# Small TensorE groups moved beside one another, and all late slots in one loop, in a sparse attention with two layers of experts

## The diff under test

Six things change. In the units, the scores of the next unit follow both halves of the gated step instead of standing between them, and VectorE's masking follows in the same order. In the projection, a tile's logits are computed just ahead of the turn of the next tile, except for the last ones of a run of tiles. In a slot's step, the next slot's rows are turned in the middle of the second layer, just ahead of the hidden rows. TensorE's late slots, the last two included, are one loop. GpSimd looks at the possible slot counts from the highest down, and fills a small tile once before its last scatter. Its gather goes one slot further at the high end, which 13 slots do not reach.

```diff
-                if t < SLOTS - 3:
+                if t < SLOTS - 2:
                     gather(t + 3)
...
-            for t in range(NT - 1, SLOTS):
+            for t in reversed(range(NT - 1, SLOTS)):
                 with pool.If(slots == t + 1):
+
+                    pool.wait_ge(y_done, t + 1)
+                    pool.memset(awake[:, :], 0.0)
                     scatter(t)
...
             for n in range(UPB, UNITS):
                 s = UNIT_STEP + n - UPB
                 half_step(2 * s)
+                half_step(2 * s + 1)
                 if n < UNITS - 1:
                     scores(n + 1)
                 if ("q", n // G + 1) in TURN and n % G == 0:
                     turn_q(n // G + 1)
                 if n == UPB:
                     sum_parts()
-                half_step(2 * s + 1)
                 turn_weights(n)
...
                 half_step(2 * s)
+                if 0 < i < TPB:
+                    logits(i - 1)
                 if i < TPB:
                     turn_x2(i)
                 half_step(2 * s + 1)
-                if i < TPB:
+                if i == TPB - 1:
                     logits(i)
...
-                project(t, ((FT // 3 - 1, lambda: turn_x2(t - 1)), (2 * FT // 3 - 1, lambda: logits(t - 1)),
+                def former():
+                    if t > TPB + 1:
+                        logits(t - 2)
+                    turn_x2(t - 1)
+
+                def latest():
+                    if t == NT - 1:
+                        logits(t - 1)
+
+                project(t, ((FT // 3 - 1, former), (2 * FT // 3 - 1, latest),
...
             def slot_step(t, r_next):
 
+                def turns():
+                    turn_rows(t + 1, r_next)
+                    turn_hidden(t)
+
                 hidden(t)
-                if not (isinstance(t, int) and t == SLOTS - 1):
-                    turn_rows(t + 1, r_next)
-                results(t - 1, between=lambda: turn_hidden(t))
+                results(t - 1, between=turns)
...
-            with pe.Fori(NT // 2, SLOTS // 2 - 1) as j:
+            with pe.Fori(NT // 2, SLOTS // 2) as j:
                 with pe.If(slots > 2 * j):
                     slot_step(2 * j, 1)
                     with pe.If(slots > 2 * j + 1):
                         slot_step(2 * j + 1, 0)
-            with pe.If(slots > SLOTS - 2):
-                slot_step(SLOTS - 2, 1)
-                with pe.If(slots > SLOTS - 1):
-                    slot_step(SLOTS - 1, 0)
             results(last, bank=LAST_Y_B)
...
                 gate(s)
+                gated(s)
                 if n < UNITS - 1:
                     masked(n + 1)
-                gated(s)
```

More of the change, by code:

```diff
@@ L295, in sparse_attention_moe @@
         counts = own("counts", [P, 3], I32)
+        awake = own("awake", [P, 1])
         assert BASE + kept[0] <= 229368, kept[0]
@@ L731, in gather @@
                     pool.wait_ge(xs_turned, t - 1)
+                col = min(t, SLOTS - 1)
                 pool.indirect_dma_start(xs[:, t % 2, :], None, x2_rows,
-                                        bass.IndirectOffsetOnAxis(ap=gidx[:, t:t + 1], axis=0))\
+                                        bass.IndirectOffsetOnAxis(ap=gidx[:, col:col + 1], axis=0))\
                     .then_inc(xs_in[t % 2], 16)
@@ L782, in _ @@
                         pool.wait_ge(y_stored[r], 16 * ((t + 2 - r) // 2))
-                        pool.wait_ge(xs_in[r], 16 * ((min(t + 4, SLOTS) - 1 + r) // 2))
+                        pool.wait_ge(xs_in[r], 16 * ((min(t + 4, SLOTS + 1) - 1 + r) // 2))
         @block.tensor
```

## The program it belongs to

```python
# attention: B=2, H=8, S=768, D=64; block 32, window 16
k_sum = k.reshape(B, H, nb, block, D).max(axis=3)
v_sum = v.reshape(B, H, nb, block, D).mean(axis=3)
scores_l = scale * q @ k.T            # kept where |i - j| < window
scores_s = scale * q @ k_sum.T + log(block)
a = softmax(concat(scores_l, scores_s))
x = a @ concat(v, v_sum)              # then (B*S, H*D) = (1536, 512)
# gated layer, d_ff = 1536
x = (silu(x @ w_gate) * (x @ w_val)) @ w_out
# 8 experts, one per token (argmax), F = 1024
e_idx = argmax(x @ r_gate)
for e in range(8):
    h = maximum(x[e_idx == e] @ w1[e], 0)
    out[e_idx == e] = gate_w * sigmoid(x @ r_scale)[:, e] * (h @ w2[e])
```

## The kernel as it stood

| | |
|---|---|
| median of 3 runs | 579.83 us |
| profiled execution, and its span | 580.75 us, 579.0 us |
| TensorE busy (weight loads) | 562.1 us, 97% (493.1 us) |
| VectorE, ScalarE, GpSimd busy | 226.8, 214.1, 201.8 us |
| chain that ended last, TensorE's share | 92% |
| remainder of the turned rows on GpSimd (L738) | 1.28 us each |
| remainder of half of the hidden rows on GpSimd (L745) | 1.41 us each |
| slots whose first layer was computed | 13 (0 to 12) |

### Its profile

How to read it: one execution, slowest core, us unless ns; L and a number is a source line. 1 busy time by engine, 2 the same in 40 slices (tenths; PEclk the granted TensorE clock), 3 DMA queues, 4 the chain that set the end, 5 groups by cost and what they waited for, 6 DMA issues and landing times.

```text
span 579.0 us, 10000 instructions
## 1 busy us (share of the span) xinstructions
PE 562.1 (97%) x3654; PEld 493.1 (85%) x3655; DVE 226.8 (39%) x444; ACT 214.1 (37%) x398; POOL 201.8 (35%) x171
## 2 busy tenths in 40 slices
PE   8999999999999999999999999999999999999984
PEld 7578989899999888999999988887788888888863
DVE  3695465554447222214623242316758052400000
ACT  5586543554445111222222234240243443344330
POOL 4436342233565200031322307000147545545441
PEclk9999999999999999999999999999999999999997
DMA  9999932211542301012132014301247332211110
GB/s 212 209 224 229 205 82 57 57 38 37 182 121 62 92 36 37 19 38 73 38 91 72 2 58 179 110 18 37 70 166 277 106 109 87 77 36 38 53 40 19
DMA packets 86714, 53.44 MB, mean 92 GB/s; under 512 B 46479, under 2 KB 77199, under 8 KB 86672
## 3 DMA queue, kind: packets, MB, share of 16 engines
q1 hardware_dynamic: 84352, 45.52, 30.1%
q0 software_dynamic: 2320, 7.34, 3.7%
HBM read 46.56 MB, written 6.55 MB: 92 GB/s over the span
## 4 chain that ended last, share of the span: by engine, by line
PE 92%; DVE 3%; issue 1%; DMA 1%; ACT 1%; POOL 0%; SPq 0%; POOLq 0%; DVEq 0%
PE ps L901 12%; PE ps L903 12%; PE ps L902 12%; PE ps L1170 8%; PE ps L1172 8%; PE ps L1171 8%; PE ps L919 6%; PE ps L921 6%; PE ps L920 6%; PE ps L792 2%; PE ps L839 2%; PE ps L1196 2%; PE ps L947 2%; PE ps L815 2%; DVE sc L1602 1%
## 5 line engine op out<-in xcount | busy, mean ns | idle before, releaser
L901 PE MATMUL ps<-xTh,wh 128*128 128x384 f32 x384 | 133.1, 347 | 0.0
L903 PE MATMUL ps<-xTh,wl 128*128 128x384 f32 x384 | 128.9, 336 | 0.0
L902 PE MATMUL ps<-xTl,wh 128*128 128x384 f32 x384 | 128.6, 335 | 0.0
L673 POOL TENSOR_TENSOR wl<-wraw,wh 128x1024 fp32r<-128x1024 f32 x24 | 58.9, 2455 | 176.1 <-ACT wh L1330 176.1
L901 PEld LDWEIGHTS ps<-xTh,wh 128*128 128x128 f32 x384 | 72.2, 188 | 2.1 <-issue 1.1
L902 PEld LDWEIGHTS ps<-xTl,wh 128*128 128x128 f32 x384 | 72.3, 188 | 0.1
L903 PEld LDWEIGHTS ps<-xTh,wl 128*128 128x128 f32 x384 | 72.1, 188 | 0.0
L1343 ACT ACTIVATE th<-ps 128x384 f32<-128x384 f32 x48 | 23.6, 491 | 114.3 <-PE ps L903 114.3
L919 PE MATMUL ps<-woh,ah 128*128 128x512 f32 x144 | 57.4, 398 | 0.6 <-DVE acts L1644 0.6
L1635 DVE SCALAR_TENSOR_TENSOR u<-th,ps 128x384 f32<-128x384 f32 x48 | 26.6, 554 | 76.5 <-ACT th L1343 76.5
L921 PE MATMUL ps<-woh,al 128*128 128x512 f32 x144 | 56.3, 391 | 0.0
(11 more groups left out here) (224 smaller groups left out, 908.7 us busy)
## 6 DMA issues: line engine op xcount, KB each, us to landing
staged<-in_moe_w SPq DMA_DIRECT2D x24, 512.0 KB, 4.2
wraw<-in_moe_w_gate SPq DMA_DIRECT2D x24, 256.0 KB, 3.1
wraw<-in_moe_w_val SPq DMA_DIRECT2D x24, 256.0 KB, 3.5
vw<-in_v SPq DMA_DIRECT2D x20, 192.0 KB, 5.1
kraw<-in_k SPq DMA_DIRECT2D x12, 256.0 KB, 4.9
qraw<-in_q SPq DMA_DIRECT2D x12, 256.0 KB, 5.3
vraw<-in_v SPq DMA_DIRECT2D x6, 512.0 KB, 7.0
woraw<-in_moe_w_out SPq DMA_DIRECT2D x12, 256.0 KB, 5.2
```

What stands on the lines that cost most here:

```text
L673: pool.tensor_tensor(wl[:, r, :, :], wraw[:, r, :, :], wh[:, r, :, :].bitcast(F32), ALU.subtract)\
L901: pe.matmul(o, wh[:, n % 2, part, col], xTh[b][:, t, tok], start=(t == 0), stop=False)
L902: pe.matmul(o, wh[:, n % 2, part, col], xTl[b][:, t, tok], start=False, stop=False)
L903: mm = pe.matmul(o, wl[:, n % 2, part, col], xTh[b][:, t, tok], start=False, stop=(t == KT - 1))
```

## Expected

The prediction took TensorE to bound every stage touched. Its terms, 2.2 us for joins, 0.7 for the pause, 0.8 for the clock and 0.6 for tests, sum to 4.3 us, so 575.5 us, within 572.8 to 578.3 us.

## Timing with the edit

About level: a run takes 0.45% less time than it did.

The changed kernel takes 577.53 us, the median of 7 runs (576.99 to 578.98); the kernel before, run beside it, 580.21 us (579.46 to 581.57, 7 runs). The ratio is 0.9955, 95% interval 0.9940 to 0.9969: faster by 0.45%, some 2.7 us. The profiled execution took 576.99 us, 0.5 us less than the median, and that of the kernel before 580.75 us, 0.5 us more than its own; so the two traces differ by more than the medians.

A forecast was written before the change was run, and what follows sets the result against it.

The forecast's parts named there:

- TensorE bounds the stages: In every stage the change touches, TensorE is busy 562.1 of 579.0 us; time it gives up comes off the end, unless starved.
- About 30 joins at 0.09 us less some double counting, 2.2 us: Units, projection tiles and slots: one return to large products fewer for 11 units, about 9 tiles, 12 slots; 2.7 us, taken as 2.2.
- Rows turned in the middle of the second layer leave 1 us before the next first layer: In each slot's step, the turned rows were claimed to be ready about 1 us before the next first layer, so engines keep up.
- The way in which the prediction could go wrong, 0.4 us of waiting in each of 12 slots: Strongest way to the other side: no slack for turned rows; with a longer last pause 581.5 us; chance of slower 0.06.
- The pause at the end shrinks from 2.19 to 1.4 us: Before the last products: single loop drops a long jump, but GpSimd's remainders and gather leave about 1.4 us; gives back 0.7 us.
- The clock's 1.6 us in half of the cases: After the last pause: some eight products slowed by the fallen clock, 1.6 us, won back in about half the cases, 0.8 us.
- Seven tests fewer behind the last scatter, 0.6 us: End of the span, GpSimd: seven tests of later slot counts now come ahead of the last scatter, saving about 0.6 us.

## Looking back

### Why the prediction was right as a whole and off in its parts

Forecast were 4.3 us less, 575.5 us within 572.8 to 578.3 us, from 579.8 us. Measured are 577.53 us, 2.7 us or 0.45% below the kernel before (ratio 0.9955, interval 0.9940 to 0.9969). The time lies in the range, with the direction right and the size too large by over half. The main cause of the gain is twofold: TensorE's small groups now follow one another in the units and in the router's logits, and the end of the kernel holds less that is neither product nor copy. With scores and logits moved alone, the kernel won 1.3 us in the trace. At the end, the traces show 0.7 us of a pause and 0.9 us of tests won, and a fall of the clock gone that costs 1.6 us and had come in some executions only.

- **TensorE bounds the stages.** Right: the same product starts 0.07 us early after the units and 0.85 us early at slot 0's second layer, and both differences stay as they are through stretches that the change leaves alone.
- **About 30 joins at 0.09 us less some double counting, 2.2 us.** This step failed in size. The price of a return to the large products was read rightly, but a small group that follows another costs more than alone: four row transposes took 0.44 us in front of eight others, 0.35 us by themselves. Eleven moved scores won 0.55 us, 0.05 us each; nine moved logits 0.78 us, 0.09 us each; the joined turns of the slots nothing. So 1.3 us were won where 2.2 us were forecast.
- **Rows turned in the middle of the second layer leave 1 us before the next first layer.** In most slots the 1 us was there, but not in all of them. With the expert's weights being rounded on VectorE at the same time, GpSimd's remainder of these rows took 2.23 us in the changed kernel, and 2.39 us in a kernel with only this part, in place of 1.28 us. Such long remainders are in the trace of the kernel before too (up to 2.19 us), where the earlier turn left room for them. The slots up to the last cost the changed kernel 0.3 us where a gain was forecast. The way in which the prediction could go wrong, 0.4 us of waiting in each of 12 slots, thus came true in one slot, with some 0.27 us. With the rows turned early again and all else changed, the kernel took 576.85 us, 0.9949 of the kernel before, and its trace was 0.5 us shorter over the same stretch; with this part alone the kernel took 580.18 us against 579.40 us. The Trainium skill, in "SBUF — State Buffer", section "SBUF: two separate sides", says that GpSimd and VectorE share a pair of ports and that one holding it, for instance VectorE with two inputs in SBUF, blocks the other for a whole instruction. The trace agrees: VectorE's instruction has two such inputs and took 1.22 us, and GpSimd's took 0.95 to 1.11 us more.
- **The pause at the end shrinks from 2.19 to 1.4 us.** Right: 1.50 us, and the reason too (2.19 less 1.4 us is 0.8 us, though, not the 0.7 us of the sum). The single loop alone brought it to 1.27 us, with as many tests passed as before and one packet of instructions fewer; the changed kernel waits 0.2 us longer, since GpSimd's remainders come later. With the two last slots' code put back into the changed kernel it was 2.16 us. The pause is not the same in every execution: with TensorE's code as before and only GpSimd's tests reordered it was 1.88 us, and with only the slots' turns joined 1.64 us. So the loop's share of the pause is 0.1 to 1.0 us, depending on which two traces are set side by side, and 0.5 us by the executions without a fall of the clock (578.64 us with only the loop changed, 579.12 us before).
- **The clock's 1.6 us in half of the cases.** The size of a fall was right (1.6 us between the medians with and without one). The share, a half, was near by luck: it was put on the changed kernel, as if the kernel before always suffered the fall and the shorter pause spared it in one execution of two. It fell there in 19 of 48 executions whose clock is known (13 of 31 and 6 of 17), so 1.6 us times 0.4, or 0.6 us, is what its disappearance is worth on average. In 25 executions of three kernels with the late slots in one loop (7 of the changed kernel, 12 and 6 of others) it never fell. In the profiled execution of the kernel before it fell and in that of the changed kernel it did not; so the traces differ by 3.8 us and the medians by 2.7 us.
- **Seven tests fewer behind the last scatter, 0.6 us.** Right in kind, and low in size: 0.9 us. It is six tests fewer, 0.15 us each, since the test of 12 slots went from ahead of the scatter to behind it; the prediction had put under 0.1 us on a test. With only these tests reordered the kernel took 578.62 us against 579.67 us. The fill of a small tile ahead of the scatter did nothing: it takes 0.82 us from ScalarE's end to the scatter with it, and without it. The Trainium skill, in "Advanced Engine Details and Errata", section "Control Flow Timing", has about 108 ns for a compare-and-branch; in the trace they follow one another at 0.15 us, which is the price here.
- **Sum, from the traces and the share of falls:** 0.55 + 0.78 - 0.32 + 0.70 + 0.6 + 0.9 = 3.2 us, which the interval of the measurement (1.8 to 3.5 us) holds. It is above the 2.7 us of the medians, and the 0.70 us of the pause are its least firm term: against the shortest pause seen with the code apart, 1.64 us, it would be 0.1 us and the sum 2.6 us.

What stays open: why a pause of about 2 us lets the clock fall in one execution and not in the next. Pauses of 1.64, 1.88 and 2.16 us were seen without a fall, ones of 2.19 and 2.23 us with one, so length alone may or may not decide. Open is also why the pause itself differs between executions; that the jump waits for instructions to be fetched is the reading of one packet fewer and was not tested by itself. It was not tried to lengthen the pause by itself.

### What to carry to other kernels

Joining small groups of a busy TensorE pays some 0.05 to 0.1 us a join, and only if what the moved group feeds keeps its slack even when another engine's instruction takes twice its time. Look at what stands between the last products and the end of the span: code that is jumped over and tests that come after the last store are paid in full, at 0.5 us on average, and up to 1 us, for two slots' worth of code, and 0.15 us a test. Where a profile shows a granted clock that fell, ask in how many executions it does, before its price goes into a sum.

### What the runs showed of the hardware

Behind a pause of TensorE of 2.19 us its clock fell to 1.2 GHz for some 3 us. By the mean clock of each execution that happened in 19 of 48 executions of one and the same kernel, which splits its times in two groups 1.6 us apart; in kernels whose profiled pauses were 1.3 to 1.5 us it happened in none of 25. And a GpSimd subtraction of 1.28 us took 2.23 to 2.39 us when VectorE subtracted beside it.
